# A fused attention and gated-convolution kernel: a run's first transposes moved behind the mixes ahead, low weights split by columns, an earlier key load

## The chip, the cores and the metric

The kernel runs on one core of a Trainium2 chip. The metric is the device time of one execution in microseconds (us), the median of several runs. Engines: PE is TensorE (matmuls and transposes), ACT ScalarE, DVE VectorE, POOL GpSimd, SP SyncE, which issues all loads and stores.

## The reference

Inputs are float32. Four batches, 8 heads, 576 positions, head width 64.

```python
def _attn_ref(q, k, v):                      # window of 128 keys, ALiBi bias
    scores = scale * np.matmul(q, k.transpose(0, 1, 3, 2))
    scores = np.where(mask, scores + bias[None], -1000000000.0)
    attn = softmax(scores)                   # rows divided by (sum + 1e-09)
    return np.matmul(attn, v)

def _moe_ref(x, w_in, conv_w, w_out):        # 512 -> 1024 -> 512
    h = np.maximum(x @ w_in, 0.0)
    gate = sigmoid(conv of h over 3 positions, per channel)
    return h * gate @ w_out

def _moe2_ref(x, w_val, conv_w, w_out):      # 512 -> 512 -> 512
    gate = sigmoid(causal conv of x over 5 positions, per channel)
    return gate * (x @ w_val) @ w_out

def reference(**kwargs):
    x = attention output, heads side by side
    return _moe2_ref(_moe_ref(x))
```

## The kernel before

**Tiling.** Attention works in steps. A step is one pair of heads for one tile of 128 queries; a batch has 5 tiles (the last of 64 queries) of 4 pairs, so 20 steps, and all batches 80. Two steps make a slot (g holds steps 2g and 2g + 1). The convolutions work in 8 chunks, each half a batch (288 positions), and each chunk c in 24 beats j: beats 0 to 7 are the up products (`up(c, j)`, 128 of the 1024 hidden channels each), beats 8 to 11 the value products of the chunk before (`val(c - 1, m)`), beats 12 to 19 the down products (`down`), beats 20 to 23 the output products of the chunk before (`out`).

**Precision.** Except for chunk 0's up products, which are plain float32 matmuls, each product is made of three: high weights by high input, high weights by low input, low weights by high input (lines 945 to 947). The high part is the rounded copy (`w_hi`), the low part the difference (`w_lo`, in the place of the raw weights `w_raw`). A weight panel is 128 x 1024. The four panels of the first weights (`P_IN` to `P_IN + 3`, one for each 128 input channels) are rounded by ACT (`w_in_high`, line 522) at beats 12 to 15 of chunk 0 and their low parts made by POOL (`w_in_low`, line 429) in pieces of 256 columns. Up product m reads columns 128 m to 128 m + 127 of all four panels.

**A step.** PE makes scores into PSUM banks 4 and 5 (`scores`, line 866). DVE adds the bias, finds the maximum and writes `probs` (line 642); ACT takes the exponentials (line 464); DVE divides by the sum (`divide`, line 697, counted by `probs_normal`). PE transposes the probabilities, two or three blocks of 128, into bank 6 (`turn`, line 886, counted by `turned`); it first waits until ACT has copied out the step before (`copied`). ACT copies them to `probs_t` (`turned_rows`, line 487). PE multiplies them by the values into bank 7 (`mix`, line 906), and after a tile's four steps ACT copies bank 7 out (`tile_rows`, line 505).

**Order.** The order is written out by hand, once, in `walk` (line 305), and every engine goes through the same walk with its own bodies. The first 6 slots come before chunk 0. The other slots are put into the beats of chunks 0 to 6 in runs (`slots_of`, line 287): in chunk 0 at beats 1, 3, 5, 7, closed at beat 12; in even chunks at beats 12, 14, 16, 18, closed at 20; in odd chunks at beats 10 to 20, closed at 22. A run begins at g = 6, 10, 16, 20, 26, 30 and 36 (`first_of_run`). In a slot PE does `turn(2g)`, the scores of two slots later, the two mixes of the slot before, `turn(2g + 1)`; a run's first slot has no mixes, since the last mixes of a run are done in its close (line 936). ACT does, in a slot, the copies of the first turn, one step's exponentials, the copies of the second turn, a tile's copy where one is done, another step's exponentials (line 479; up beats have their own order, line 580).

**Banks.** Banks 4 to 7 serve attention in the slots and up products in between: `attention_left` (line 956) makes the up product of bank 6 wait until ACT has copied the run's last turn.

**SP's queue at the start** (lines 369 to 377): queries and keys of tile 0, values 0, weight panel 0, queries and keys of tile 1, values 1, the taps, panels 1 and 2. Then SP walks.

**POOL** in chunk 0 and 1: rounds four panels (beats 0 to 3), `g1_low` (line 434: the low part of a gated hidden block, two beats behind its up product), a seam, `w_in_low` at beats 12 to 15, the split of two more panels at beats 16 and 17, then chunk 1's `g1_low`. A gated block lies in a ring of four (`conv`); ACT's `center_rows` (line 533) of block n waits for `g1_low` of block n - 4.

Of the kernel before, what the change touches and what calls it, by code (L numbers as in the profile page):

```python
# [68 lines left out]
PANEL = 1024  # L69
# [17 lines left out]
def attention_and_gated_convolutions(nc, q_in, k_in, v_in, panels_in, taps1_in, taps2_in, y_out):  # L87
    with ExitStack() as ctx:
# [194 lines left out]
        def first_of_run(g):  # L283

            return 2 * g % STEPS in (0, FIRST)

        def slots_of(c):

            if c == 0:
                return FIRST // 2, FIRST_SLOTS, FIRST_CLOSE  # L290
            if c >= LAST:
                return 0, (), None
            if c % 2 == 0:
                return (STEPS * (c // 2) + FIRST) // 2, EVEN_SLOTS, EVEN_CLOSE
            return STEPS * (c // 2 + 1) // 2, ODD_SLOTS, ODD_CLOSE
# [22 lines left out]
        def _(sp):  # L318
# [48 lines left out]
                    store(*out_of(c, j))  # L367

            load_queries_and_keys(0)
            load_values(0)  # L370
            load_panel(0)
            load_queries_and_keys(1)
            load_values(1)
            sp.dma_start(taps1[:, :, :], taps1_in).then_inc(taps_loaded, 16)
            sp.dma_start(taps2[:, :, :], taps2_in).then_inc(taps_loaded, 16)
# [7 lines left out]
        def _(pool):  # L383
# [42 lines left out]
                pool.tensor_tensor(x_lo[:, :, SEAM:PLAIN * P], x_raw[:, :, SEAM:PLAIN * P],  # L426
                                   x_hi[:, :, SEAM:PLAIN * P], ALU.subtract).then_inc(seam_split, 1)

            def w_in_low(n):

                pool.wait_ge(w_in_rounded, n + 1)
                low_pieces(n, w_in_split)

            def g1_low(c, m):
                n = KW * c + m
# [10 lines left out]
            def beat(c, j, g, closed):  # L446
                if c == 0 and j < P_VAL - P_OUT:
                    round_panel(P_OUT + j)
                if c < CHUNKS and 2 <= j < KW + 2:
                    g1_low(c, j - 2)  # L450
                if c == 0 and j == KW + 2:
                    seam_low()
                if c == 0 and DOWN0 <= j < DOWN0 + P_OUT:
                    w_in_low(j - DOWN0)
                if c == 0 and j in (DOWN0 + P_OUT, DOWN0 + P_OUT + 1):
                    split_panel(P_VAL + j - DOWN0 - P_OUT)
                if c == 1 and j in (KW + 2, KW + 6):
                    split_panel(P_OUT2 + (j - KW) // 4)
# [4 lines left out]
        def _(act):  # L463
# [13 lines left out]
                    exps(step)  # L477

            def slot(g):
                turned_rows(2 * g)  # L480
                exps_of(2 * g + LOOK - 1)
                turned_rows(2 * g + 1)
                if g % 2 == 0 and not first_of_run(g):
                    tile_rows(g // 2 - 1)
                exps_of(2 * g + LOOK)
# [28 lines left out]

            def close(g):
                tile_rows(g // 2)

            def seam_high():
                act.wait_ge(up_done, KW)
# [59 lines left out]

            def beat(c, j, g, closed):  # L580
                if g is not None and j < KW:
                    turned_rows(2 * g)
                    exps_of(2 * g + LOOK - 1)
                    turned_rows(2 * g + 1)
                    if g % 2 == 0 and not first_of_run(g):
                        tile_rows(g // 2 - 1)
                elif g is not None:
                    slot(g)
                if closed is not None:
                    close(closed)  # L590
                if c < CHUNKS and j < KW:
                    hidden_rows(c, j)
                if c < CHUNKS and j < KW:
                    center_rows(c, j)
                if c < CHUNKS and 1 <= j < KW + 1:
                    gate_rows(c, j - 1)
                if g is not None and j < KW:
                    exps_of(2 * g + LOOK)
                if c < CHUNKS and 2 <= j < KW + 2:
                    g1_high(c, j - 2)  # L600
                if c == 0 and j == KW + 2:
                    seam_high()
                if c == 0 and DOWN0 <= j < DOWN0 + P_OUT:
                    w_in_high(j - DOWN0)
                if c > 0 and 0 <= j - VAL0 < KM:
                    g2_high(c - 1, j - VAL0)
                if c < CHUNKS and DOWN0 <= j < OUT0 and down_of(c, j)[1] == 1:
                    x2_high(c, down_of(c, j)[0])
                if out_of(c, j):
                    out_rows(*out_of(c, j))  # L610
                if c < CHUNKS and j >= OUT0 + 2:
                    gate2_rows(c, 2 * (j - OUT0) - KM)
                    gate2_rows(c, 2 * (j - OUT0) - KM + 1)
# [251 lines left out]
        def _(pe):  # L865
# [60 lines left out]
                last.then_inc(mixed, 1)  # L926

            def slot(g):
                turn(2 * g)
                scores(g + LOOK // 2)  # L930
                if not first_of_run(g):
                    mix(2 * g - 2)
                    mix(2 * g - 1)
                turn(2 * g + 1)

            def close(g):
                mix(2 * g)
                mix(2 * g + 1)

            def product(out, w_at, hi, lo, of, first=True, final=True):  # L940

# [14 lines left out]
            def attention_left(c, bank):  # L956
# [1 line left out]
                if bank in (4, 5):  # L958
                    pe.wait_ge(scores_kept, scored_by(c))
                elif bank == 6:  # L960
                    pe.wait_ge(copied, end_of_steps(c))
                else:
                    tiles_left(end_of_steps(c) // PAIRS)

# [6 lines left out]
            def up(c, m):  # L971
# [16 lines left out]
                for k in range(KM):  # L988
# [4 lines left out]
                        last = pe.matmul(banks[bank][:, 0:READ], w_raw[:, P_IN + k, m * P:m * P + P],  # L993
                                         x_raw[:, k, at:at + READ], start=first, stop=final)
                    else:
                        if c == 1 and m == 0:
                            pe.wait_ge(w_in_split, (k + 1) * (PANEL // PIECE))
                        last = product(banks[bank][:, 0:READ], lambda k: (P_IN + k, m * P),
                                       lambda k: x_hi[:, k, at:at + READ], lambda k: x_lo[:, k, at:at + READ],
                                       [k], first=first, final=final)  # L1000
# [125 lines left out]
```

## Time and profile before

| | us |
|---|---|
| median of 3 runs | 444.31 |
| lowest and highest | 442.09, 445.78 |
| the profiled execution | 443.83 |
| its span, first to last instruction | 442.0 |
| PE busy | 416.1 |
| DVE busy | 318.8 |
| ACT busy | 277.4 |
| POOL busy | 88.9 |

The profile is one execution. Times in a timeline are from the span's start. A row of it is a group of like instructions that stand together; the bracket at its end is the idle time of the engine before it and the instruction that ended that time. A wait put down to one instruction can belong to another that the same wait names. Matmuls overlap, so that the time from one start to the next, not the length of one, is what a matmul costs in a row of them.

### The profile page before, as it was taken

The page shows a single profiled execution, that of the slowest core. Times are in us where ns is not written, and L with a number is a line of the kernel's source. Part 1 is how long each engine was busy: PE and PEld are TensorE (multiplying, and loading weights), DVE is VectorE, ACT ScalarE, POOL GpSimd, SP SyncE. Part 2 cuts the span into 40 slices and gives each one's busy share as a digit, 9 for nine tenths or more (in the row PEclk, how much of TensorE's full clock was granted, in tenths as well). Part 3 has the DMA queues.
Part 4 walks back from the last instruction along what each step waited for, and adds up shares of the span by engine and source line. Part 5 has one row for each costly group of instructions (what it writes and reads, how often), then busy time and mean ns, then how long its engine had stood idle before and what let it go on. Part 6 is the DMA issues. An engine that isn't in the chain of part 4 may idle for free.

```text
span 442.0 us, 10152 instructions
## 1 busy us (share of the span) xinstructions
PE 416.1 (94%) x3632; PEld 380.0 (86%) x3632; DVE 318.8 (72%) x1118; ACT 277.4 (63%) x906; POOL 88.9 (20%) x125
## 2 busy tenths in 40 slices
PE   3788999889999999999999999999999999999997
PEld 2455779778899988998889988998889989999997
DVE  6665897789994778378894868468895777547760
ACT  4696785586667754486775855387765864276132
POOL 2011339966001400041000500023000320014000
PEclk9999999999999999999999999999999999999999
DMA  8829120000122002300213002120221000000002
GB/s 261 287 77 319 48 92 7 1 1 13 66 72 88 0 1 74 108 19 0 74 49 114 1 1 73 42 86 1 73 49 56 14 0 1 26 31 0 2 15 93
DMA packets 24274, 25.84 MB, mean 58 GB/s; under 512 B 6048, under 2 KB 18336, under 8 KB 24224
## 3 DMA queue, kind: packets, MB, share of 16 engines
q1 hardware_dynamic: 24224, 25.20, 18.0%
q8 instruction: 29, 0.48, 0.5%
q14 instruction: 21, 0.17, 0.1%
HBM read 20.47 MB, written 4.72 MB: 57 GB/s over the span
## 4 chain that ended last, share of the span: by engine, by line
PE 76%; ACT 11%; POOL 5%; issue 2%; DVE 2%; DMA 1%; SPq 1%; ACTq 0%; DVEq 0%
PE bank L945 19%; PE bank L946 18%; PE bank L947 18%; PE bank L922 7%; PE bank L891 6%; PE bank L881 5%; POOL w_lo L416 4%; PE bank L993 3%; ACT conv L540 2%; ACT bank L531 2%; ACT conv L546 2%; DMA k_all<-k_t 1%; ACT g_hi L553 1%; ACT probs L470 1%; POOL g_lo L437 1%
## 5 line engine op out<-in xcount | busy, mean ns | idle before, releaser
L945 PE MATMUL bank<-g_hi,w_hi 128*128 128x288 f32 x384 | 116.2, 303 | 0.1
L946 PE MATMUL bank<-g_lo,w_hi 128*128 128x288 f32 x384 | 113.4, 295 | 0.0
L947 PE MATMUL bank<-g_hi,w_lo 128*128 128x288 f32 x384 | 113.2, 295 | 0.0
L437 POOL TENSOR_TENSOR g_lo<-conv,g_hi 128x288 fp32r<-128x288 f32 x64 | 52.8, 826 | 286.8 <-ACT g_hi L553 286.8
L741 DVE SCALAR_TENSOR_TENSOR conv<-bank,taps,conv 128x288 f32<-128x288 f32 (+1 forms) x128 | 65.7, 514 | 57.2 <-ACT conv L540 56.9
L945 PE MATMUL bank<-x_hi,w_hi 128*128 128x290 f32 (+1 forms) x352 | 104.3, 296 | 2.1 <-POOL w_lo L416 2.1
L946 PE MATMUL bank<-x_lo,w_hi 128*128 128x290 f32 (+1 forms) x352 | 104.2, 296 | 0.0
L947 PE MATMUL bank<-x_hi,w_lo 128*128 128x290 f32 (+1 forms) x352 | 103.9, 295 | 0.0
L945 PEld LDWEIGHTS bank<-g_hi,w_hi 128*128 128x128 f32 x384 | 72.3, 188 | 1.1 <-issue 0.5
L946 PEld LDWEIGHTS bank<-g_lo,w_hi 128*128 128x128 f32 x384 | 72.4, 188 | 0.0
L947 PEld LDWEIGHTS bank<-g_hi,w_lo 128*128 128x128 f32 x384 | 72.3, 188 | 0.0
L799 DVE SCALAR_TENSOR_TENSOR gate<-bank,taps,gate 128x288 f32<-128x288 f32 (+4 forms) x128 | 65.7, 513 | 4.4
L945 PEld LDWEIGHTS bank<-x_hi,w_hi 128*128 128x128 f32 x352 | 66.4, 189 | 2.7 <-POOL w_lo L416 2.5
L947 PEld LDWEIGHTS bank<-x_hi,w_lo 128*128 128x128 f32 x352 | 66.6, 189 | 0.0
L470 ACT ACTIVATE probs<-probs,neg_max 128x192 f32<-128x192 f32 (+2 forms) x144 | 62.0, 433 | 7.0 <-DVE neg_max L656 6.9
L946 PEld LDWEIGHTS bank<-x_lo,w_hi 128*128 128x128 f32 x352 | 66.3, 188 | 0.0
L891 PE MATMUL bank<-identity,probs 128*128 128x128 f32 x208 | 39.3, 291 | 13.6 <-ACT probs_t L503 12.5
L571 ACT CAST x_hi<-bank 128x288 fp32r<-128x288 f32 x32 | 12.8, 399 | 52.0 <-PE bank L947 52.0
L891 PEld LDWEIGHTS bank<-identity,probs 128*128 128x128 f32 x208 | 24.4, 144 | 24.3 <-issue 15.5
L688 DVE TENSOR_SCALAR probs<-probs,inverse 128x192 f32<-128x192 f32 (+2 forms) x144 | 41.5, 326 | 2.8
L656 DVE CUSTOM_DVE_ANT_0 probs<-bank,bias 128x192 f32<-128x192 f32 (+2 forms) x144 | 39.9, 330 | 4.7 <-PE bank L881 4.4
L881 PE MATMUL bank<-k_all,q_tile 64*64 64x192 f32 (+2 forms) x576 | 36.4, 342 | 6.4 <-DMA k_all<-k_t 4.9
(52 smaller groups left out, 566.2 us busy)
## 6 DMA issues: line engine op xcount, KB each, us to landing
w_raw<-panels SPq DMA_DIRECT2D x12, 512.0 KB, 6.6
y_t<-y_sb SPq DMA_DIRECT2D x32, 144.0 KB, 1.7
q_tile<-q_t SPq DMA_DIRECT2D x16, 256.0 KB, 3.0
k_all<-k_t SPq DMA_DIRECT2D x16, 256.0 KB, 3.9
v_tile<-v_tiles SPq DMA_DIRECT2D x16, 256.0 KB, 2.8
q_tile<-q_t SPq DMA_DIRECT2D x4, 128.0 KB, 2.9
k_all<-k_t SPq DMA_DIRECT2D x4, 128.0 KB, 3.3
v_tile<-v_tiles SPq DMA_DIRECT2D x4, 128.0 KB, 2.7
```

What stands on the lines that cost most here:

```text
L437: pool.tensor_tensor(g1_lo[:, m, :], conv[n % DEPTH][:, :], g1_hi[:, m, :], ALU.subtract).then_inc(g1_lo_done, 1)
L470: last = act.activation(probs[r][:, lo:hi], probs[r][:, lo:hi], ACT.Exp, bias=neg_max[r][:, half:half + 1], scale=-1.0, accum_out=total[r] ...
L656: ins = dve.tensor_tensor_reduce(probs[r][:, to:end], scores_at(step, half)[:, lo - SUB * half:hi - SUB * half], bias_of(hp, t, half), -SC ...
L688: ins = dve.tensor_scalar(probs[r][:, lo:hi], probs[r][:, lo:hi], inverse[r][:, half:half + 1], None, ALU.mult)
L741: dve.scalar_tensor_tensor(out=out, in0=banks[up_bank(c, m)][:, at + skip_first:at + HALF - skip_last], scalar=taps1[:, tap, m:m + 1], in1 ...
L799: dve.scalar_tensor_tensor(out=out, in0=banks[m][:, tap + skip:tap + HALF], scalar=taps2[:, tap, m:m + 1], in1=out, op0=ALU.mult, op1=ALU. ...
L881: last = pe.matmul(scores_at(step, half)[rows_of(h, half), lo - SUB * half:hi - SUB * half], q_tile[tile % 2][head, hp, SUB * half:SUB * h ...
L891: last = pe.transpose(t_ps[:, P * n:P * n + P], probs[step % RING][:, P * n:P * n + P], identity[:, :])
L922: last = pe.matmul(o_ps[rows, P * hp:P * hp + SUB * subs], v_tile[key_tile % V_RING][0:keys, P * hp + HEAD * h:P * hp + HEAD * (h + 1)], t ...
L945: pe.matmul(out, w_hi[:, p, col:col + P], hi(k), start=start, stop=False)
L946: pe.matmul(out, w_hi[:, p, col:col + P], lo(k), start=False, stop=False)
L947: last = pe.matmul(out, w_lo[:, p, col:col + P], hi(k), start=False, stop=stop)
```

## The change

Three edits. First, `turn` of a run's first step and ACT's copies of it are done in the close of the run ahead, behind its last mixes, on PE and on ACT (`close`), and left out of the slot (`turned_early`); this holds for steps 12, 20, 32, 40, 52, 60 and 72. Steps 12, 32, 52 and 72 have three blocks and three copies, the others two. Bank 6 is then free for an up product one copied step later, and `attention_left` waits for that. Second, POOL makes the low parts of the first weights column group by column group, each over all four panels, instead of panel by panel; PE waits for four pieces before every second up product of chunk 1, instead of for four pieces of one panel before each quarter of the first. Third, SP issues the loads of queries and keys of tile 1 right behind those of tile 0.

```diff
+        def turned_early(g):
+            return g > 0 and first_of_run(g)
...
             load_queries_and_keys(0)
+            load_queries_and_keys(1)
             load_values(0)
             load_panel(0)
-            load_queries_and_keys(1)
             load_values(1)
...
-            def w_in_low(n):
-                pool.wait_ge(w_in_rounded, n + 1)
-                low_pieces(n, w_in_split)
+            def w_in_low(i):
+                at = PIECE * i
+                for n in range(P_OUT):
+                    pool.wait_ge(w_in_rounded, n + 1)
+                    pool.tensor_tensor(w_lo[:, n, at:at + PIECE], w_raw[:, n, at:at + PIECE],
+                                       w_hi[:, n, at:at + PIECE], ALU.subtract).then_inc(w_in_split, 1)
...
-                if c == 0 and DOWN0 <= j < DOWN0 + P_OUT:
+                if c == 0 and DOWN0 <= j < DOWN0 + PANEL // PIECE:
                     w_in_low(j - DOWN0)
...
# ACT: in slot and in beat (up beats)
-                turned_rows(2 * g)
+                if not turned_early(g):
+                    turned_rows(2 * g)
...
             def close(g):
                 tile_rows(g // 2)
+                if 2 * g + 2 < ALL_STEPS:
+                    turned_rows(2 * g + 2)
...
# PE: in slot
-                turn(2 * g)
+                if not turned_early(g):
+                    turn(2 * g)
...
             def close(g):
                 mix(2 * g)
                 mix(2 * g + 1)
+                if 2 * g + 2 < ALL_STEPS:
+                    turn(2 * g + 2)
...
                 elif bank == 6:
-                    pe.wait_ge(copied, end_of_steps(c))
+                    pe.wait_ge(copied, min(end_of_steps(c) + 1, ALL_STEPS))
...
-                        if c == 1 and m == 0:
-                            pe.wait_ge(w_in_split, (k + 1) * (PANEL // PIECE))
+                        if c == 1 and m % 2 == 0:
+                            pe.wait_ge(w_in_split, m // 2 * P_OUT + k + 1)
```

## Rows read from the trace of the kernel before

**Rows 1.** page: busy us by engine; PE's granted clock in 40 slices

```profile
PE 416.1 (94%) x3632; PEld 380.0 (86%) x3632; DVE 318.8 (72%) x1118; ACT 277.4 (63%) x906; POOL 88.9 (20%) x125
...
PEclk9999999999999999999999999999999999999999
```

**Rows 2.** waits of the whole run: us in total, times, longest

```profile
PE bank L891 <- ACT probs_t L503: 12.5, 15, 1.8
```

**Rows 3.** the start: chain that ended last (start, us, what), then PE's timeline

```profile
3.48 6.27 DMA k_all<-k_t
...
9.79 1.56 PE L881 MATMUL bank<-k_all,q_tile 64*64 64x192 f32 x16 [0.47 <-DMA k_all<-k_t]
...
22.51 0.88 PE L881 MATMUL bank<-k_all,q_tile 64*64 64x192 f32 x16
```

**Rows 4.** PE's timeline, begin of chunk 0 and first slot of its run

```profile
35.10 2.22 PE L993 MATMUL bank<-x_raw,w_raw 128*128 128x290 f32 x8 [0.70 <-ACT x_raw L512]
...
37.16 0.49 PE L891 MATMUL bank<-identity,probs 128*128 128x128 f32 x3
...
37.58 0.87 PE L881 MATMUL bank<-k_all,q_tile 64*64 64x192 f32 x8
...
39.24 0.52 PE L891 MATMUL bank<-identity,probs 128*128 128x128 f32 x3 [0.79 <-ACT probs_t L503]
```

**Rows 5.** PE's timeline, first up product of chunk 1

```profile
75.91 0.29 PE L945 MATMUL bank<-x_hi,w_hi 128*128 128x290 f32 x1
...
79.57 0.40 PE L945 MATMUL bank<-x_hi,w_hi 128*128 128x290 f32 x1 [2.08 <-POOL w_lo L416]
```

**Rows 6.** PE's timeline, first two slots of chunk 1's run

```profile
94.67 0.38 PE L891 MATMUL bank<-identity,probs 128*128 128x128 f32 x2
...
94.98 0.88 PE L881 MATMUL bank<-k_all,q_tile 64*64 64x192 f32 x16
...
97.64 0.41 PE L891 MATMUL bank<-identity,probs 128*128 128x128 f32 x2 [1.78 <-ACT probs_t L503]
...
103.36 0.41 PE L891 MATMUL bank<-identity,probs 128*128 128x128 f32 x2 [0.51 <-ACT probs_t L503]
```

**Rows 7.** POOL's timeline: low pieces of the first weights, chunk 1's g1_low

```profile
68.37 11.15 POOL L416 TENSOR_TENSOR w_lo<-w_raw,w_hi 128x256 fp32r<-128x256 f32 x16
...
87.50 1.59 POOL L437 TENSOR_TENSOR g_lo<-conv,g_hi 128x288 fp32r<-128x288 f32 x2
```

**Rows 8.** ACT's timeline, end of chunk 0 to the slots of chunk 1

```profile
66.17 2.94 ACT L526 CAST w_hi<-w_raw 128x1024 fp32r<-128x1024 f32 x3
...
69.31 1.05 ACT L526 CAST w_hi<-w_raw 128x1024 fp32r<-128x1024 f32 x1
...
88.41 0.50 ACT L540 ACTIVATE conv<-bank,taps 128x288 f32<-128x288 f32 x1 [0.74 <-POOL g_lo L437]
...
102.47 0.43 ACT L565 CAST g_hi<-gate 128x288 fp32r<-128x288 f32 x1 [0.48 <-DVE gate L767]
...
102.81 0.26 ACT L500 COPY probs_t<-bank 128x128 f32<-128x128 f32 x1
```

**Rows 9.** DVE's timeline, last gated block of chunk 1

```profile
95.23 0.45 DVE L749 SCALAR_TENSOR_TENSOR conv<-conv,bank 128x288 f32<-128x288 f32 x1 [0.51 <-ACT conv L546]
```

**Rows 10.** PE's timeline, first slot of chunk 2's run (three such)

```profile
153.67 0.87 PE L881 MATMUL bank<-k_all,q_tile 64*64 64x192 f32 x8
...
155.33 0.52 PE L891 MATMUL bank<-identity,probs 128*128 128x128 f32 x3 [0.79 <-ACT probs_t L503]
```

**Rows 11.** PE's and ACT's timeline, first two slots of chunk 3's run (two such)

```profile
201.31 0.41 PE L891 MATMUL bank<-identity,probs 128*128 128x128 f32 x2 [1.00 <-ACT probs_t L503]
...
206.47 0.44 PE L891 MATMUL bank<-identity,probs 128*128 128x128 f32 x2
...
205.94 0.26 ACT L503 COPY probs_t<-bank 64x128 f32<-64x128 f32 x1
```

**Rows 12.** DVE's timeline, the last value rows there

```profile
204.96 0.45 DVE L767 SCALAR_TENSOR_TENSOR gate<-gate,bank 128x288 f32<-128x288 f32 x1 [0.69 <-PE bank L947]
```

More of the change, by code:

```diff
@@ L581, in beat @@
                 if g is not None and j < KW:
-                    turned_rows(2 * g)
+                    if not turned_early(g):
+                        turned_rows(2 * g)
                     exps_of(2 * g + LOOK - 1)
@@ L928, in slot @@
             def slot(g):
-                turn(2 * g)
+                if not turned_early(g):
+                    turn(2 * g)
                 scores(g + LOOK // 2)
```

## The prediction

> **What bounds the kernel now.** I read the page first, then the waits of TensorE, then the timeline around each wait, one engine at a time. TensorE (PE) is busy 94% of the span [rows 1], so a change can only shorten the few stretches in which it stands idle. The waits view puts the most of that idle time, 12.5 us in 15 pieces, down to one cause: a transpose waiting for ScalarE (ACT) to have emptied the one PSUM bank that all transposes share [rows 2]. The reader should then look at where these pieces lie, and ask what ACT was waiting for in turn. There are three kinds. In the start, PE and ACT alternate, and this loop is not touched. At the first slot of each later run (seven of them) `turn(2g)`, `scores`, `turn(2g+1)` stand together with no mixes between, so the second turn waits for the copies of the first: 0.79 us at chunks 0, 2, 4 and 6, 1.00 us at chunks 3 and 5, 1.78 us at chunk 1 [rows 4, 6, 10, 11]. And in chunk 1, PE waits 2.08 us for a low weight piece [rows 5].
>
> The clock has to be read beside this. The granted clock is in its top tenth in every slice [rows 1], yet 16 score matmuls of the same shape take 1.56 us at 9.8 us and 0.88 us at 22.5 us [rows 3]: by durations PE works at the lower of its two levels (1.2 GHz) after its idle beginning, and at 2.4 GHz from somewhere between.
>
> **Queries and keys of tile 1 sooner.** The key load was issued at 3.48 us and took 6.27 us, behind a value tile and a weight panel; `scores(2)` waits 0.47 us for it [rows 3]. Two issues move ahead of `load_values(0)` and `load_panel(0)` on SP's queue; no wait moves with them (for tile 1 the wait before them is for zero steps). The panel's first reader is the first up product at 35.10 us [rows 4], so about a microsecond later costs nothing there; the values' reader, the first mix, comes behind the scores of this row and of the next slot. With the load early, 0.47 us goes; next late is the PE and ACT loop itself, which moves as a whole. I take **-0.46**. Bounds: 0, and the 0.68 us that one scores group loses to the low clock [rows 3], should the clock rise one group sooner (or later, with the sign turned).
>
> **The turn moved, chunk 0, first run (g = 6).** Before: turn at 37.16, scores at 37.58, wait 0.79, second turn at 39.24 [rows 4]. Eight score matmuls are issued in 39.24 - 0.79 - 37.58 = 0.87 us or a little less. After: `turn(12)` (three transposes, 0.42 us to the scores behind it) stands behind the last mixes ahead of 35.10, where PE idles 0.70 us for the copy of a finished tile [rows 4], so it is free there. Its three ACT copies fall behind that tile copy, while ACT has nothing until the first up product is done. In the slot the scores then start 0.42 us sooner and the second turn needs nothing any more: 0.42 + 0.79, and some 0.07 of issue, **-1.28**. The stage up to chunk 0's down products is paced by PE, with ACT idle before each product it takes up, so I let the gain stand; bounds 0 and -1.28.
>
> **Low weights by columns, and the turn of chunk 1 (g = 10).** Here the two largest waits lie, and here I expect nothing. PE's first up product of chunk 1 starts at 75.91 and stops until 79.57 for the fourth panel's low pieces [rows 5]. GpSimd (POOL) makes 16 pieces in 11.15 us from 68.37 on [rows 7], about 0.70 each. By columns, the four pieces for products 0 and 1 are done at 68.37 + 4 x 0.70 = 71.2, well before 75.91; the last at 79.5, needed 6 products later. PE's wait goes: it is over 2 us ahead. But POOL makes as many pieces as before and reaches its next duty, `g1_low` of chunk 1, at 87.50 all the same [rows 7]. ACT's centre rows wait for that (0.74 us at 88.41 [rows 8]); from there ACT runs without a pause, VectorE (DVE) follows (its last `gated` at 95.23 waits for ACT [rows 9]), then values, then `g2_high(0, 3)` at 102.47, which waits for DVE, and behind it in ACT's queue the copies of `turn(22)` at 102.81 [rows 8]. These release PE at 103.36 [rows 6]. None of the links from 87.50 to 103.36 waits for PE. So PE, early at 79.57 and spared the 1.78 us at 97.64, waits the longer: first for `gated` before the value products, then at the turn of 103.36. About 2.08 + 1.78 + 0.51 us of waits become two of 2 to 3 us.
>
> The change even adds here. `turn(20)` now comes before the down products; its two copies (0.26 us for the one shown [rows 8], overlapping, so between 0.26 and 0.52 together) stand in ACT's queue ahead of the four roundings of the first weights. Behind them in that queue: `x2_high`, the gates, and DVE behind these. The fourth rounding ends at 69.31 + 1.05 = 70.36 now [rows 8]; by panels POOL wanted it at 68.37 + 12 x 0.70 = 76.8, by columns it wants it with its fourth piece, at 70.46. So 0.3 us later on ACT becomes some 0.2 to 0.4 us on POOL and on the whole chain: **+0.3**. The extra waits on POOL (16 for 4) are met ones; so are PE's for `w_in_split` and `copied`. Bounds: +0.5, and, if I read the chain wrongly and all of the waits go, -4.4.
>
> **The turn moved, chunks 2, 4 and 6.** Scores at 153.67, wait, second turn at 155.33 [rows 10]; before the two other such slots the same wait of 0.79 us stands. The moved turn costs PE at the close of the run ahead what it saves in the slot. What remains is the wait and its issue: if the scores issue in 0.80 us, 155.33 - 153.67 - 0.80 = 0.86 us. The three copies at the close lie on ACT between a finished tile's copy and the next output product, where it waits for PE. Everything behind, down products, x2 rows and the next slots, starts from PE. 3 x 0.86 = **-2.58**; bounds 0 (another engine is as late) and -2.58.
>
> **The turn moved, chunks 3 and 5.** The slot saves the first turn, 94.98 - 94.67 = 0.31 us for two blocks [rows 6], and the 1.00 us wait; the close ahead pays 0.31. But the next slot's second turn, now at 206.47, needs the copies that end at 205.94 + 0.26 = 206.20 [rows 11], behind `g2_high` and a DVE `val_rows` that waited only 0.69 us for PE [rows 12]. That chain can come 0.69 us sooner, plus about 0.13 of slack: 0.82 gross, 0.5 net. 2 x 0.5 = **-1.0**; bounds 0 and -2.0.
>
> **Sum.** -0.46 - 1.28 + 0.3 - 2.58 - 1.0 = -5.0 us. The profiled execution took 443.83 us (span 442.0 and 1.8 around it): 443.8 - 5.0 = **438.8 us**. The median of the runs is 444.31, so against it the same sum gives 439.3; the runs spread over 3.7 us.
>
> **Rivals.** (1) Chunk 1 does give its waits back as time, another 4.4 + 0.3 us: 438.8 - 4.7 = 434.1. For it: PE's waits there are the longest of the run. Against: rows 7 to 9, a chain with no PE in it. (2) The gains of the first 40 us are lost again in the attention loop or to a later rise of the clock: 438.8 + 1.74 = 440.5. For it: PE and ACT alternate there, and most of the 15 waits for ACT's copies are of that kind [rows 2]; against it: they alternate without a third engine, so an earlier start moves both. (3) The change does not do what it says in the down chunks: the second turn then waits for DVE or for ACT's exponentials instead, all five later gains vanish, 438.8 + 3.6 = 442.4. Against: the two turns' inputs were normalised in the run ahead. (4) Slower: in chunk 1 the waits, now 2 us and less, merge into idle stretches of near 3 us, and PE falls to its lower level. The place is the value products at about 91 us and the down products from 103.6 us. The price is half of the time that it stays there; the wait at 103.36 covers the first 2.4 us. It turns the sum to slower once it stays low for over 2 x (5.0 + 2.4) = 15 us. For it: in the beginning PE was slow up to some point between 12 and 22 us. Against: after 2.08 us of idleness at 79.57 the matmul takes 0.40 us [rows 5], like any first one after a wait. At 8 us low in dense work it costs 4 - 2.4 = 1.6 us: 440.4.
>
> The Trainium skill (TensorE: Matmul & The Clock Gate, section "Part 1: The HAM clock gate") says the throttled half rate is the default, that activity releases it, and that idleness brings it back; it would therefore speak for the fourth rival. The start of this trace agrees with the first half of it (1.56 against 0.88 us); no row here shows the clock falling again. By that rule the time would be rival 4's.
>
> **How the numbers follow.** Chances: forecast 0.58 (its own range 437 to 440.5), rival 1 0.10, rival 2 0.13, rival 3 0.12, rival 4 0.07 (0.04 of it slower than before). The range leaves out the slower part (0.04), rival 1 but for its near side (0.10) and half of rival 3 (0.06): 435.5 to 442.0. A difference of 1% (4.4 us) is about what a measurement of this kernel can tell from none; faster than that means under 439.9. Three quarters of the forecast and rival 1 lie there, with a little of rivals 2 and 4: 0.56. Within 1%: the rest, 0.39. Slower: 0.05.
>
> **What would show it.** Right: no wait of PE for a key load near 9 us; the first slots of runs without a wait between the two turns; no wait for a low weight piece; POOL starting `g1_low` of chunk 1 19.1 to 19.6 us after its first low piece (87.50 - 68.37 = 19.1 before), and PE idle over 2 us before the value products and before the second turn of slot 11; chunks 2 to 6 shorter by 0.5 to 0.9 us each. Wrong: if slot 11's second turn comes under 34 us after POOL's first low piece (103.36 - 68.37 = 35.0 before), the chain is not bound as I say; if the chunks after it are not shorter, another engine was as late as PE.

## The result, and the profile after

The changed kernel took 440.95 us, median of 20 runs (438.76 to 444.78); the kernel before took 444.56 us in the 20 runs beside it (441.87 to 447.9). The ratio is 0.9925, with a 95% interval of 0.9897 to 0.9954: 0.75% faster by that ratio (3.6 us between the medians), inside the 1% that I called "within". The profiled execution took 440.43 us, its span 438.6 us, against 443.83 and 442.0 before. The forecast was 438.8 (439.3 against the median), its range 435.5 to 442.0.

The page of the changed kernel, against [rows 1]: busy us by engine, then PE's granted clock in 40 slices.

```profile
PE 416.8 (95%) x3632; PEld 381.0 (87%) x3632; DVE 318.8 (73%) x1118; ACT 278.0 (63%) x906; POOL 89.2 (20%) x125
...
PEclk9999999998999999999999999999999999999999
```

PE has the same 3632 instructions and is busy 0.7 us longer, in a span shorter by 3.4 us; and one slice, the tenth (about 99 to 110 us), is below the top tenth, which none was before. So idle time was removed, and in one place the matmuls themselves became slower.

PE's waits over the whole run, as in [rows 2] (us in total, times, longest):

```profile
PE bank L902 <- ACT probs_t L511: 8.0, 10, 2.3
PE bank L892 <- DMA k_all<-k_t: 5.0, 1, 5.0
PE bank L959 <- DVE conv L760: 2.9, 1, 2.9
```

The wait for ACT's copies went from 12.5 us in 15 pieces to 8.0 in 10. The loads of keys make one wait now, the first. A wait of 2.9 us for DVE is new: it is the one before the value products of chunk 1.

PE's timeline, where the first edit works in chunk 0, against [rows 4]:

```profile
34.40 0.55 PE L902 MATMUL bank<-identity,probs 128*128 128x128 f32 x3
35.17 2.22 PE L1007 MATMUL bank<-x_raw,w_raw 128*128 128x290 f32 x8 [0.22 <-ACT x_raw L520]
37.32 0.87 PE L892 MATMUL bank<-k_all,q_tile 64*64 64x192 f32 x8
38.12 0.55 PE L902 MATMUL bank<-identity,probs 128*128 128x128 f32 x3
```

The three transposes of `turn(12)` (L902) stand ahead of the first up product, in what was idle time (0.70 us of it before, 0.22 left). In the slot the scores come at once, and the second turn behind them without a wait.

PE's timeline in the first slots of chunk 2 and of chunk 3, against [rows 10, 11]:

```profile
154.37 0.87 PE L892 MATMUL bank<-k_all,q_tile 64*64 64x192 f32 x8
155.17 0.55 PE L902 MATMUL bank<-identity,probs 128*128 128x128 f32 x3
...
205.61 0.41 PE L902 MATMUL bank<-identity,probs 128*128 128x128 f32 x2 [0.30 <-ACT probs_t L511]
```

In chunk 2 the scores take 0.80 us and the second turn follows at once; before, it was 1.66 us from the one to the other. In chunk 3 a wait of 0.30 us is left.

Now chunk 1. PE's timeline there, against [rows 5, 6]:

```profile
90.66 0.40 PE L959 MATMUL bank<-x_hi,w_hi 128*128 128x288 f32 x1 [2.88 <-DVE conv L760]
90.89 0.29 PE L960 MATMUL bank<-x_lo,w_hi 128*128 128x288 f32 x1
...
102.64 0.66 PE L902 MATMUL bank<-identity,probs 128*128 128x128 f32 x2 [2.32 <-ACT probs_t L511]
102.95 0.59 PE L959 MATMUL bank<-g_hi,w_hi 128*128 128x288 f32 x1
103.34 0.44 PE L960 MATMUL bank<-g_lo,w_hi 128*128 128x288 f32 x1
103.58 0.44 PE L961 MATMUL bank<-g_hi,w_lo 128*128 128x288 f32 x1
...
105.96 0.30 PE L959 MATMUL bank<-g_hi,w_hi 128*128 128x288 f32 x1
106.10 0.29 PE L960 MATMUL bank<-g_lo,w_hi 128*128 128x288 f32 x1
```

The waits of 2.08, 1.78 and 0.51 us have become two, of 2.88 and 2.32. After the second, the matmuls start 0.24 us apart, and from 105.96 on 0.13 us apart. The granted clock (last but two of the columns: us, PE busy, clock, DMA share, GB/s) says the same:

```profile
100.00:103.00 3.00, 0.68 (x9) 0.92 0.00 0
103.00:106.00 3.00, 3.00 (x15) 0.51 0.02 5
106.00:109.00 3.00, 3.00 (x36) 1.00 0.00 0
```

PE fell to the lower of its two levels (0.51 of 2.4 GHz is 1.2 GHz) for some 3 us. Behind the wait of 2.88 us it did not.

**Where the 3.4 us lie.** The shift of each place in the run, after minus before:

| place | before | after | shift | what this stretch adds |
|---|---|---|---|---|
| first up product | 35.10 | 35.17 | +0.07 | +0.07 |
| POOL's first low piece | 68.37 | 67.28 | -1.09 | -1.16 |
| second turn, slot 11 (chunk 1) | 103.36 | 102.64 | -0.72 | +0.37 |
| second turn, first slot of chunk 2's run | 155.33 | 155.17 | -0.16 | +0.56 |
| second turn, second slot, chunk 3 | 206.47 | 205.61 | -0.86 | -0.70 |
| the same, chunk 4 (first slot) | 258.46 | 256.66 | -1.80 | -0.94 |
| the same, chunk 5 | 309.60 | 307.11 | -2.49 | -0.69 |
| the same, chunk 6 | 361.60 | 358.17 | -3.43 | -0.94 |
| end of the span | 442.0 | 438.6 | -3.4 | 0 |

The stretch to chunk 2 holds a gain of 1.66 - 0.80 = 0.86 in the slot and so a loss of 0.56 + 0.86 = 1.42 us. The slow matmuls account for it: 12 starts take 105.96 - 102.95 = 3.01 us where the same 12 at full clock take about 1.7 (0.22 for the first, 0.13 for each other), and the two transposes ahead 0.31 for 0.17: some 1.5 us together.

### The profile page after: what moved, and what is told of

It is laid out like the page before. It is cut to its first block, busy times and chain, and to the rows that moved or that the text cites. A ratio compares the mean times of both kernels' runs of the same rounds, so it can differ in the third digit from the quotient of the medians.

```text
span 438.6 us, 10153 instructions
## 1 busy us (share of the span) xinstructions
PE 416.8 (95%) x3632; PEld 381.0 (87%) x3632; DVE 318.8 (73%) x1118; ACT 278.0 (63%) x906; POOL 89.2 (20%) x125
## 4 chain that ended last, share of the span: by engine, by line
PE 74%; ACT 9%; DVE 9%; POOL 4%; issue 2%; DMA 1%; SPq 0%; DVEq 0%; ACTq 0%
PE bank L959 18%; PE bank L960 18%; PE bank L961 18%; PE bank L933 7%; PE bank L902 6%; PE bank L892 6%; POOL w_lo L438 2%; ACT conv L550 2%; PE bank L1007 2%; DVE conv L752 2%; ACT bank L541 2%; DVE probs L667 1%; ACT conv L556 1%; POOL w_lo L420 1%; DVE probs L699 1%
## 5 line engine op out<-in xcount | busy, mean ns | idle before, releaser
L902 PE MATMUL bank<-identity,probs 128*128 128x128 f32 x208 | 40.1, 295 | 9.1 <-ACT probs_t L511 8.0
L933 PE MATMUL bank<-probs_t,v_tile 128*64 128x128 f32 (+2 forms) x576 | 41.7, 276 | 0.4 <-ACT probs_t L511 0.4
```

The source lines that it names most:

```text
L902: last = pe.transpose(t_ps[:, P * n:P * n + P], probs[step % RING][:, P * n:P * n + P], identity[:, :])
L933: last = pe.matmul(o_ps[rows, P * hp:P * hp + SUB * subs], v_tile[key_tile % V_RING][0:keys, P * hp + HEAD * h:P * hp + HEAD * (h + 1)], t ...
```

## The experiments

Two theories of chunk 1 were tried against each other: that its chain POOL, ACT, DVE, ACT sets slot 11's second turn, whatever PE waits for on the way (mine); and that PE's waits there are worth their time (rival 1). Then the price of the clock's fall, and what the chain itself hangs on. Of each kernel four numbers are compared: where the first up product starts, the time from there to the end of the span (which leaves out a start that varies by chance), the time from POOL's first low piece to slot 11's second turn, and PE's waits in chunk 1.

| kernel | median (runs), or one time | first up product | from there to the end | POOL to slot 11 |
|---|---|---|---|---|
| before, profiled | 443.83 | 35.10 | 406.9 | 34.99 |
| after, profiled | 440.43 | 35.17 | 403.43 | 35.36 |
| e1 | 443.19 (1) | 34.09 | 407.31 | 35.39 |
| e2 | 443.19 (1) | 33.82 | 407.58 | 35.66 |
| e3 | 440.46 (10) | 34.91 | 403.69 | 35.57 |
| e4 | 437.99 (4) | 34.91 | 401.69 | 35.09 |
| e5 | 438.29 (7) | 36.25 | 401.15 | 33.86 |
| e6 | 445.53 (1) | 36.85 | 406.85 | 34.43 |
| e7 | 439.13 (10) | 39.35 | 401.65 | 34.46 |
| e8 | 439.35 (4) | 35.68 | 401.92 | 35.34 |
| e9 | 436.72 (6) | 34.87 | 400.43 | 33.10 |
| e10 | 441.07 (1) | 36.60 | 402.7 | 34.56 |

**One edit at a time.** e1 is the kernel before with the third edit alone:

```diff
             load_queries_and_keys(0)
+            load_queries_and_keys(1)
             load_values(0)
             load_panel(0)
-            load_queries_and_keys(1)
```

> Only the key load of tile 1 is moved. Theory (the earlier load takes bandwidth from tile 0's keys): the first scores start at 4.8 to 5.1 us, against 4.47 before; the 0.47 us wait ahead of scores(2) is gone; the third turn starts at 12.5 to 12.7 us, against 12.57, so nothing is gained. Rival (the late first load of the changed kernel's profile was chance): first scores at 4.4 to 4.6 us, the third turn at 12.1 us, 0.4 us sooner.

The wait near 9 us was gone. But the first scores started at 5.51 us here (4.47 before, 4.96 after, 4.20 to 5.51 over all profiles of the new order, 4.42 to 5.25 over those of the old), so whether the edit itself delays the first load can't be told from one profile: e5, with the same order, has them at 4.20. Neither the theory (4.8 to 5.1 us) nor the rival (4.4 to 4.6 us) had 5.51. From the first up product on, nothing was gained. This profile shows something else: the clock falls behind the wait of 2.08 us for the low piece. PE's timeline and granted clock:

```profile
78.55 0.61 PE L945 MATMUL bank<-x_hi,w_hi 128*128 128x290 f32 x1 [2.08 <-POOL w_lo L416]
78.95 0.45 PE L946 MATMUL bank<-x_lo,w_hi 128*128 128x290 f32 x1
...
77.00:80.00 3.00, 1.46 (x6) 0.70 0.00 0
```

It cost little there. The next wait of PE for ACT, 1.78 us in [rows 6], is 1.02 in e1, and POOL to slot 11 takes 0.40 us more than before (35.39 against 34.99). Slow matmuls ahead of a wait use up the wait first.

e2 is the kernel before with the second edit alone:

```diff
-            def w_in_low(n):
-                pool.wait_ge(w_in_rounded, n + 1)
-                low_pieces(n, w_in_split)
+            def w_in_low(i):
+                at = PIECE * i
+                for n in range(P_OUT):
...
-                        if c == 1 and m == 0:
+                        if c == 1 and m % 2 == 0:
...
```

> Only the low weights are made by columns. Theory (POOL, ACT and DVE bind chunk 1, not PE): PE's 2.08 us wait for a low piece goes, a wait of 2.4 to 2.7 us appears before the first value product, the second turn of slot 10 still waits 1.7 to 1.9 us, and from POOL's first low piece to the second turn of slot 11 it takes 34.9 to 35.3 us (35.0 before). Time as before, granted clock 1.000. Rival (PE's wait was on the path): 32.5 to 33 us for that stretch, and the run 2 us shorter.

The wait of 2.08 us went, and came back where the chain said: 2.52 us before the value products, then 0.35 and 1.07 at the two turns, and POOL to slot 11 took 35.66 us, longer than before by 0.67. Nothing gained, where rival 1 wanted 32.5 to 33 us: it falls, and with it the idea that a wait that is removed is time that is won.

The expectation missed too: the clock was to stay at 1.000, the second turn of slot 10 to wait 1.7 to 1.9 us, and the stretch to take 34.9 to 35.3 us. In e2 the clock fell in the value products behind the 2.52 us wait. The slow products used up most of slot 10's wait, and DVE's second value rows waited for PE. PE's granted clock there, then DVE:

```profile
92.00:95.00 3.00, 3.00 (x14) 0.50 0.00 0
...
95.07 0.45 DVE L770 SCALAR_TENSOR_TENSOR gate<-gate,bank 128x288 f32<-128x288 f32 x1 [0.32 <-PE bank L950]
```

The clean measure of the second edit is e4 below, where chunk 1 has that edit, its turns as before and the full clock: 2.57 us of wait before the value products in place of 2.08 for the low piece, and 35.09 us against 34.99.

e3 is the changed kernel with edits two and three undone, so the first edit alone:

```diff
-            load_queries_and_keys(1)
             load_values(0)
             load_panel(0)
+            load_queries_and_keys(1)
...
-                if c == 0 and DOWN0 <= j < DOWN0 + PANEL // PIECE:
+                if c == 0 and DOWN0 <= j < DOWN0 + P_OUT:
...
-                        if c == 1 and m % 2 == 0:
+                        if c == 1 and m == 0:
```

> Only the turns are moved; weights by panels and loads as before. Theory: PE still waits 2.1 us for a low piece, not before the value products, and 2.2 to 2.6 us at the second turn of slot 11; behind that single wait the clock falls as in the changed kernel (mean 0.996), so chunk 1 pays 1.3 to 1.6 us for it; the run is 3.0 to 3.6 us shorter than before, the same as the whole change. Rival (the clock falls only because two waits near 3 us follow each other): mean clock 1.000, 4.7 to 5.1 us shorter.

Ratio to before 0.9948 (0.9903 to 0.9993), and 403.69 us from the first up product to the end, against 403.43 for all three. The moved turns are the whole gain, to 0.3 us. The clock fell twice in this profile, behind the 2.08 us wait for the low piece and behind one of 1.79 us at slot 11's second turn (2.2 to 2.6 were expected). The first fall came only when PE had worked again for 0.5 us: the first matmul behind the wait still takes 0.40 us, as in [rows 5].

```profile
78.23 0.40 PE L956 MATMUL bank<-x_hi,w_hi 128*128 128x290 f32 x1 [2.08 <-POOL w_lo L420]
...
78.74 0.44 PE L956 MATMUL bank<-x_hi,w_hi 128*128 128x290 f32 x1
```

**The price of the fallen clock.** e4 is the changed kernel with one of the seven turns, step 20's in chunk 1, back in its slot:

```diff
-            return g > 0 and first_of_run(g)
+            return g > 0 and first_of_run(g) and g != STEPS // 2
...
-                if 2 * g + 2 < ALL_STEPS:
+                if 2 * g + 2 < ALL_STEPS and turned_early(g + 1):
...
-                    pe.wait_ge(copied, min(end_of_steps(c) + 1, ALL_STEPS))
+                    pe.wait_ge(copied, min(end_of_steps(c) + int(c > 0), ALL_STEPS))
```

> The changed kernel, with the turn of step 20 back in its slot in chunk 1; the six other turns stay moved. Theory: PE's idle time in chunk 1 is parted again, 2.5 to 2.9 us before the value products, 1.7 to 1.9 us at the second turn of slot 10, 0.3 to 0.6 us at that of slot 11; the clock does not fall (1.000), and POOL no longer waits 0.24 us for a rounded panel; 1.4 to 1.9 us shorter than the changed kernel, 4.8 to 5.4 us shorter than before. Rival (the fall has nothing to do with the merged wait): clock 0.996, at most 0.4 us from the changed kernel.

PE's waits in chunk 1 are three again, and the clock stays at 1.00 through all of it:

```profile
90.10 0.40 PE L959 MATMUL bank<-x_hi,w_hi 128*128 128x288 f32 x1 [2.57 <-DVE conv L760]
...
96.37 0.41 PE L902 MATMUL bank<-identity,probs 128*128 128x128 f32 x2 [1.78 <-ACT probs_t L511]
...
102.10 0.41 PE L902 MATMUL bank<-identity,probs 128*128 128x128 f32 x2 [0.51 <-ACT probs_t L511]
...
103.00:106.00 3.00, 3.00 (x28) 1.00 0.00 0
```

From the first up product to the end it is 401.69 us, 1.74 less than with the turn moved: 0.27 from the chain (35.09 against 35.36) and 1.47 from the clock. The median was 437.99, ratio 0.9897 (0.9814 to 0.998).

That could still be an effect of the order and not of idleness. e8 leaves the order alone and fills the wait: 14 matmuls into a bank that is free, whose result nobody reads.

```diff
+                if 2 * g == STEPS + 2:
+                    pe.wait_ge(g2_done, 1)
+                    for i in range(14):
+                        pe.matmul(banks[0][:, 0:HALF], w_hi[:, P_IN, 0:P], x_hi[:, 0, HALF:SEQ], start=True, stop=True)
                 turn(2 * g + 1)
```

> The changed kernel with 14 more matmuls (128x288, into a bank that is free, their result unused) in PE's long wait ahead of the second turn of slot 11: more work, nothing moved. Theory (the fall of the clock behind that wait is paid for in the down products): granted clock 1.000 there, the first down product's 12 matmuls take 1.6 us instead of 3.0, the second turn starts at the same distance from POOL's first low piece (35.4 us), and the run is 1.2 to 1.6 us shorter than the changed kernel. Rival (something else holds the down products): they take as long, and the run is as long or longer.

PE's timeline (L949 are the added matmuls) and granted clock:

```profile
100.74 2.12 PE L949 MATMUL bank<-x_hi,w_hi 128*128 128x288 f32 x14
103.14 0.41 PE L902 MATMUL bank<-identity,probs 128*128 128x128 f32 x2 [0.28 <-ACT probs_t L511]
103.31 0.38 PE L963 MATMUL bank<-g_hi,w_hi 128*128 128x288 f32 x1
103.53 0.29 PE L964 MATMUL bank<-g_lo,w_hi 128*128 128x288 f32 x1
...
103.00:106.00 3.00, 2.86 (x22) 1.00 0.00 0
```

The turn comes when it came (35.34 us after POOL's first piece, 35.36 without the filler), and from it to the end it is 334.46 us where it was 335.96: **1.50 us** is what the fall of the clock costs, with nothing else changed. Three of e8's four runs had a mean granted clock of 1.000, one 0.996. Of 20 runs of the changed kernel 18 had a mean granted clock of 0.996 and two 0.992, none 1.000, so the fall is no accident of one profile; the four timed runs of e4 and the ten of e7, which leave that turn in its slot, all had 1.000.

**What the chain hangs on.** The chain's length was taken from the rows of before as given. DVE's divisions stood out: two blocks of 64 columns took 1.08 and 1.20 us in slots 10 and 11 of the changed kernel, beside POOL's rounding and splitting of the last two panels. e5 holds POOL's work on those panels back until the slots' copies are done:

```diff
+                if c == 1 and j == KW + 2:
+                    pool.wait_ge(copied, STEPS + 3)
```

> The changed kernel; POOL begins the split of the two last panels only after ACT has copied turn(22). Theory (the last link of chunk 1's chain, DVE's divisions, is stretched by POOL's work beside it): the two divisions of slot 10 take 0.45 us instead of 1.08 and 1.20, the stretch from POOL's first low piece to the second turn of slot 11 falls from 35.4 to 33.5 to 34.0 us, PE's wait there from 2.32 to 0.4 to 0.9 us, and the clock does not fall behind it; 2.5 to 3.2 us shorter than the changed kernel if no other fall comes. Rival (the divisions are long for another reason): stretch and time as in the changed kernel. Rival (POOL's work merely moves its toll into the down products): stretch shorter, but new waits of PE behind it and the run within 1 us of the changed kernel.

DVE's divisions, first in the changed kernel, with POOL's work beside them:

```profile
96.61 1.08 DVE L699 TENSOR_SCALAR probs<-probs,inverse 128x64 f32<-128x64 f32 x2
...
99.23 1.20 DVE L699 TENSOR_SCALAR probs<-probs,inverse 128x64 f32<-128x64 f32 x2
...
96.99 1.17 POOL L415 CAST w_hi<-w_raw 128x512 fp32r<-128x512 f32 x2
98.24 2.79 POOL L420 TENSOR_TENSOR w_lo<-w_raw,w_hi 128x256 fp32r<-128x256 f32 x4
```

and then in e5:

```profile
97.62 0.69 DVE L701 TENSOR_SCALAR probs<-probs,inverse 128x64 f32<-128x64 f32 x2
...
99.73 0.45 DVE L701 TENSOR_SCALAR probs<-probs,inverse 128x64 f32<-128x64 f32 x2
```

The two divisions lost 0.39 and 0.75 us, and the chain became 35.36 - 33.86 = 1.50 us shorter. The rest of these 1.50 us is in smaller DVE rows beside POOL's work. The wait of PE at the second turn fell from 2.32 to 1.08 us (0.4 to 0.9 expected), and the clock stayed at 1.00 (in six of seven runs). From the first up product to the end that is 2.28 us less; of the 3.0 that chain and clock together would give, some 0.7 are lost again behind slot 11: from its second turn to the end it is 335.2 us, against 334.5 in e4 and e8.

These 0.7 us, the toll that the second rival named, can be placed. Matmul by matmul behind slot 11's second turn, PE in e5 falls behind PE in e4 at two places only, the mixes at 112.57 and 124.53 us, by 0.32 and 0.33 us. Each begins 0.1 us after DVE's `x_lo` rows end, which read bank 7 and for which these mixes wait. These rows come 1.04 us later behind slot 11's second turn than in e4. Here are the rows of the first place, DVE and PE in e5, then DVE in e4:

```profile
111.79 0.68 DVE L735 TENSOR_TENSOR x_lo<-bank,x_hi 128x512 fp32r<-128x512 f32 x1
112.57 1.09 PE L935 MATMUL bank<-probs_t,v_tile 128*64 128x128 f32 x16 [0.27 <-issue]
...
110.64 0.68 DVE L733 TENSOR_TENSOR x_lo<-bank,x_hi 128x512 fp32r<-128x512 f32 x1
```

POOL's rounding and splitting now runs from 102.12 to 110.64 us, beside DVE's work for these rows. That this is what makes them late is likely, not tried. e5's median was 438.29, ratio 0.990 (0.9864 to 0.9935).

The Trainium skill (SBUF — State Buffer, section "SBUF: two separate sides") says that VectorE and GpSimd share a pair of ports, and that where a VectorE instruction needs the pair too (in a two-port mode, or with two inputs from SBUF), whichever engine starts first holds it for the whole instruction while the other stands still. The rows agree in that the same two divisions took 0.45 us alone and 1.20 us beside POOL; that it was these ports no run here shows.

e6 makes the same edit in the kernel before, to see whether it helps without the change:

```diff
+                if c == 1 and j == KW + 2:
+                    pool.wait_ge(copied, STEPS + 3)
```

> The kernel before, with the same later split of the last panels. Theory: the divisions of slot 10 take 0.45 us too, but only PE's last wait of chunk 1 (0.51 us at the second turn of slot 11) can go, so the run is 0.3 to 0.6 us shorter than before, and the 1.78 us wait at the second turn of slot 10 stays (unless the clock falls ahead of it). Rival: 1.5 us or more shorter.

The chain there is 34.43 us, 0.56 less than before, and the same toll behind it eats that: 406.85 us to the end, against 406.9, where 0.3 to 0.6 us less were expected. The divisions shrank here too, from 1.06 and 1.21 us to 0.66 and 0.45, 1.16 us together; but with the turns in their slots PE waited only 0.51 us for slot 11's second turn [rows 6]. That wait is gone in e6, and PE itself is what comes last; the 1.78 us wait at the turn before stays. The same edit is worth what the wait behind it can give.

e7 joins e4 and e5:

```diff
+            return g > 0 and first_of_run(g) and g != STEPS // 2
...
+                if c == 1 and j == KW + 2:
+                    pool.wait_ge(copied, STEPS + 3)
```

> Turn of step 20 back in its slot, and the later split of the last panels. Theory: the wait of 1.78 us at the second turn of slot 10 stays and PE is then the later one, so only the 0.51 us at slot 11 goes: 0.3 to 0.6 us shorter than the kernel with the turn alone put back, and no gain over the changed kernel with the later split alone (within 1 us of it).

They don't add: 401.65 us to the end, as e4 alone. Where the clock no longer falls, and the chain gains 0.63 us by POOL's delay, the toll behind takes it (0.3 to 0.6 us less than e4 were expected). Ratio 0.9903 (0.9863 to 0.9943); its profile began late (first up product at 39.35 us), for a reason told below.

Last, the front of the chain. POOL rounds and splits two value panels between the low pieces and `g1_low`, while ACT waits for PE. e10 gives the rounding (not the low parts) of these two panels to ACT, and e9 does so on top of e5:

```diff
             def split_panel(n):
...
-                round_panel(n)
+                if n < P_OUT2:
+                    pool.wait_ge(val_rounded, n - P_VAL + 1)
...
+            def val_high(n):
+                act.wait_ge(panel_loaded[n], 16)
+                act.copy(w_hi[:, n, :], w_raw[:, n, :]).then_inc(val_rounded, 1)
...
+                if c == 0 and j == DOWN0 + P_OUT:
+                    val_high(P_VAL)
+                    val_high(P_VAL + 1)
```

> The changed kernel, with only the rounding of the value panels on ACT. Theory: the stretch from POOL's first low piece to the second turn of slot 11 is 34.3 to 34.7 us (35.4 in the changed kernel), PE's wait before the value products 1.9 to 2.2 us instead of 2.88; from the first up product of chunk 0 to the end 402.3 to 402.8 us, against 403.4, if the clock falls once as there. Rival (ACT itself is the front of the chain): 35.2 to 35.5 us.

> The changed kernel with the later split of the last panels, and with ACT instead of POOL rounding the two value panels (two copies of about 1.05 us on ACT at beat 16 of chunk 0, where ACT waits 2 us for PE). Theory (the front of chunk 1's chain is POOL, 0.81 us ahead of ACT's own pace): POOL reaches g1_low of chunk 1 some 2.4 us sooner, ACT no longer waits for it, and both PE's wait before the value products and the stretch from POOL's first low piece to the second turn of slot 11 shrink by 0.7 to 1.1 us (33.9 to 32.8 to 33.2); from the first up product of chunk 0 to the end it takes 400.1 to 400.6 us, against 401.15 with the later split alone. Rival (ACT's two copies hold up the x2 rows and with them DVE): no shorter.

POOL's timeline in e9, from the value panels' low pieces to `g1_low`:

```profile
78.41 5.63 POOL L421 TENSOR_TENSOR w_lo<-w_raw,w_hi 128x256 fp32r<-128x256 f32 x8
84.87 0.82 POOL L448 TENSOR_TENSOR g_lo<-conv,g_hi 128x288 fp32r<-128x288 f32 x1 [0.83 <-ACT g_hi L574]
```

POOL now waits for ACT at `g1_low` and no longer ACT for POOL: the front of the chain has moved to ACT. The chain lost 0.80 us in e10 (34.56) and 0.76 more than e5 in e9 (33.10). In e10 the clock still fell (0.996) behind the wait of 2.32 us; in e9 that wait is 1.07 us and the clock 1.00 (in five of six runs). e9 took 436.72 us, median of 6 runs (435.15 to 441.38), ratio 0.9834 (0.9783 to 0.9884): faster than before, and its interval lies below the changed kernel's (0.9897 to 0.9954), though the two were not run side by side.

## Why the prediction was right or wrong

- **What bounds the kernel: right.** PE's idle time was the only thing to win, and most of the waits for ACT's copies that went were those of the runs' first slots.
- **Keys of tile 1, -0.46: oversized.** The wait went, but the profile of before was one in which it happened. Of the four profiles with the old order (before, e2, e3, e6) two have it, 0.47 and 0.38 us; of the others, with the new order, none. Where it is missing, third turn minus first scores is 7.68 us, and 8.10 before. So the edit takes away an occasional 0.4 us; the term should have been about half of it. In the profile after, a first load that landed 0.49 us later hid it, and the first up product stood at +0.07. That is not rival 2: no later rise of the clock ate the gain, since the first three transposes that take 0.52 us come at 22.06 us before and at 22.12 after. The first edit alone gave practically all.
- **g = 6, -1.28: right.** -1.16 measured (the first up product to POOL's first low piece); of the 0.70 us cover of the moved turn 0.22 is left, so it was hidden as said.
- **Chunk 1, +0.3: right in size, and in mechanism but for one link.** +0.37. POOL started `g1_low` 86.78 - 67.28 = 19.5 us after its first piece (19.1 before; 19.1 to 19.6 forecast), after a wait of 0.24 us for ACT's fourth rounding; PE stood idle over 2 us at both places named. The limit of 34 us, under which the chain would have been misread, was not crossed (35.36). Rival 1 fell in e2 and, at full clock, in e4. The link is PE: the prediction spoke of "a chain with no PE in it", but the value products lie in the chain. With the clock down in them it took 35.66 us (e2). The chain was no fixed length either: e5 and e10 shortened it on POOL's and DVE's side, where the prediction had looked only at who waits for whom and taken each duration as given.
- **Chunks 2, 4 and 6, 3 x -0.86: right.** 0.86, 0.94 and 0.94.
- **Chunks 3 and 5, 2 x -0.5: undersized.** 0.70 and 0.69. The gross bound was 0.82, the net was a guess below it; a wait of 0.30 us for ACT's copies is left (205.61). Rival 3 fell with these five.
- **The step that failed: the clock, left out of the sum.** The sum was -5.0, and its terms measured +0.07 - 1.16 + 0.37 - 4.13 = -4.85. What is missing is +1.42 in chunk 2's stretch. It stood among the rivals (4), with its place ("the down products from 103.6 us") and its time (440.4 us, with 440.43 measured in the profiled execution), but at a chance of 0.07. That its price came so near (1.6 us forecast, 1.42 to 1.50 measured) is luck, as two errors cancel: it took 8 us at the lower level, where some 3 were seen, and took 2.4 us of the loss as covered. The reason given against it was [rows 5]: after 2.08 us of idleness a matmul takes 0.40 us, as at full clock. That was one execution in which the clock happened to hold; in e1 and e3 the same wait of the same length brings it down, and in e3 the first matmul behind it takes 0.40 us all the same, so that this reading couldn't tell. Nothing covered the loss, since the fall came at the end of the wait at the turn, just ahead of dense work. As the prediction itself says that two waits of 2 to 3 us come together there, the fall belonged in the sum. It also settled where the result lies: 0.56 was put on a gain of over 1%, which the other terms alone would have given in the profiled execution (4.85 us of 443.83 are 1.1%).

The rule cited in the prediction (the Trainium skill, TensorE: Matmul & The Clock Gate, "Part 1: The HAM clock gate": idleness brings the half rate back) was the better guide than the one row against it: the trace after shows 0.51 granted behind a wait of 2.32 us. It is not the whole of it: behind the wait of 2.88 us in the same trace the clock held.

What stays open: which waits bring the clock down. Of those of 1.8 to 2.9 us some did and some did not, in the same place of different executions. In the profiles of e8 and e4, without the wait of 2.32 us, it does not fall there. The few runs of e5, e8 and e9 with a mean granted clock of 0.996 have a fall whose place no profile shows.

## What to carry to other kernels

Ask of a wait that is to be removed what releases the next one: where a chain on other engines sets the end of the stretch, the waits only move and merge, and a long one on PE can bring its clock down just ahead of dense work, where the time that it stays low is paid in full. A move that pays in six places need not pay in the seventh: leave it out there, or fill the gap with cheap matmuls. Don't take one matmul at full speed behind a wait, in one profile, as a sign that the clock will hold: look at the spacing of those behind it, and at the granted clock of many runs. Before a wait seen in one profile is counted in full, look whether its cause (a load that lands early or late) repeats.

## What was not expected of the hardware

- **A fall of the clock lasts some 3 us.** So it was in each of the six falls seen in five profiles (after, e1, e2, e3 twice, e10): 12 to 14 matmuls in a row start about 0.24 us apart. It costs 1.50 us in dense work (after against e8); ahead of another wait it cost 0.40 us in e1, since that wait shrank from 1.78 to 1.02 us. It can come when PE works again: some 0.5 us behind the end of the wait in e3, 0.6 in e10, 1.4 in e2. Of 41 runs of the kernel before, made beside the experiments, 13 had a mean granted clock of 0.996 and were no slower than the others; that their fall lies where e1's does is likely, not shown.
- **The start varies more than the change gains.** The first up product starts between 33.8 and 39.35 us over the profiles, in no order that follows the kernels. Where PE leaves its lower level differs: in e2 a turn already takes 0.52 us at 17.28 us, in e7 still 0.87 us at 28.68. The profiled executions of e7 and e4 are 4.4 us apart, and so are their first up products. That this is most of the 6 us by which runs of one kernel differ is likely from that, and it is the reason why kernels are compared here from the first up product on.
- **Two divisions of 128 x 64 on DVE took 0.45 to 1.20 us**, by what POOL did beside them; holding POOL back took 0.39 + 0.75 = 1.1 us of divisions from a chain that runs over ACT and DVE.
